# Attention, two MoE layers on one core: where the first pair's decay sums come from, and when they are spread

**Profiler page.** The page is one execution under the profiler, slowest core; times in us unless marked ns, Lnnn a source line. Parts: engine busy times, 40 slices in busy tenths (PEclk is TensorE's granted clock), DMA queues, the critical chain, the costliest instruction groups (busy, mean ns, idle before and its releaser), DMA issues. The chain is left out here.

```text
span 573.6 us, 9450 instructions
## 1 busy us (share of the span) xinstructions
PE 553.6 (97%) x3634; PEld 501.7 (87%) x3634; DVE 335.2 (58%) x667; ACT 297.4 (52%) x590; POOL 55.7 (10%) x66
## 2 busy tenths in 40 slices
PE   7798999999899999999999999999999999999995
PEld 3486777778799999999999999989999899999994
DVE  4656887886845556574746557486643533344342
ACT  4677777763845446373544547366533334333331
POOL 7113111100451000000000000000000200010002
PEclk8989999999999999999999999999999999999999
DMA  5898562520276262634546252254200100001001
GB/s 134 202 275 178 123 197 83 157 74 2 87 246 222 74 220 75 221 111 184 178 167 221 96 221 74 74 150 144 74 1 0 57 0 2 0 18 39 0 1 55
DMA packets 51246, 63.64 MB, mean 111 GB/s; under 512 B 30529, under 2 KB 30561, under 8 KB 51201
## 3 DMA queue, kind: packets, MB, share of 16 engines
q1 hardware_dynamic: 48304, 57.34, 32.5%
q0 software_dynamic: 1520, 4.77, 2.3%
q10 hardware_dynamic: 1376, 0.92, 0.7%
HBM read 58.25 MB, written 4.77 MB: 110 GB/s over the span
## 5 line engine op out<-in xcount | busy, mean ns | idle before, releaser
L284 DVE TENSOR_TENSOR slot<-stage,slot 128x1024 fp32r<-128x1024 f32 x80 | 95.7, 1222 | 19.6 <-ACT slot L277 19.6
L997 ACT ACTIVATE act_t<-ps,half 128x384 f32<-128x384 f32 x48 | 27.9, 581 | 108.9 <-PE ps L790 108.9
L277 ACT ACTIVATE slot<-stage 128x1024 fp32r<-128x1024 f32 x80 | 81.6, 1052 | 1.9 <-DMA stage<-in_moe_w_out_dram 1.9
L1300 DVE SCALAR_TENSOR_TENSOR act_t<-act_t 128x384 f32<-128x384 f32 x48 | 26.8, 558 | 91.1 <-ACT act_t L997 91.1
L728 PE MATMUL ps<-xe,slot 128*128 128x288 f32 x256 | 75.3, 294 | 0.7 <-issue 0.7
L728 PE MATMUL ps<-hid,slot 128*128 128x288 f32 x256 | 75.6, 295 | 0.0
L729 PE MATMUL ps<-hid,slot 128*128 128x288 f32 x256 | 75.6, 295 | 0.0
L729 PE MATMUL ps<-xe,slot 128*128 128x288 f32 x256 | 75.6, 295 | 0.0
L730 PE MATMUL ps<-hid,slot 128*128 128x288 f32 x256 | 75.3, 294 | 0.0
L730 PE MATMUL ps<-xe,slot 128*128 128x288 f32 x256 | 75.3, 294 | 0.0
L958 ACT ACTIVATE hid<-ps 128x288 fp32r<-128x288 f32 x64 | 26.5, 415 | 91.0 <-PE ps L730 89.8
(11 more groups left out here) (170 smaller groups left out, 1048.1 us busy)
## 6 DMA issues: line engine op xcount, KB each, us to landing
stage<-in_moe_w_dram SPq DMA_DIRECT2D x32, 1024.0 KB, 5.3
cb<-c_scratch SPq DMA_DIRECT2D x7, 576.0 KB, 4.1
stage<-in_moe_w_in_dram SPq DMA_DIRECT2D x6, 512.0 KB, 3.8
stage<-in_moe_w_out_dram SPq DMA_DIRECT2D x6, 512.0 KB, 3.7
x_sorted<-x_scratch SPq DMA_DIRECT2D x9, 258.0 KB, 4.5
q_nat<-in_q_dram SPq DMA_DIRECT2D x16, 128.0 KB, 2.7
v_nat<-in_v_dram SPq DMA_DIRECT2D x16, 128.0 KB, 4.3
cb<-c_scratch SPq DMA_DIRECT2D x14, 144.0 KB, 4.4
```

The lines of the kernel that those rows point to most:

```text
L277: nc.scalar.activation(s[:, 0, at], stages[n_buf][:, at], ACT.Copy).then_inc(w_hi, 1)
L284: nc.vector.tensor_tensor(s[:, 1, at], stages[stage_of(g)[0]][:, at], s[:, 0, at].bitcast(F32), ALU.subtract).then_inc(w_lo, 1)
```

**Old kernel.**

| | us |
|---|---|
| median of 3 runs | 574.15 (572.37 to 575.91) |
| the profiled execution's own time | 575.39 |
| its span (what the profile shows) | 573.6 |
| lies around the span (575.39 - 573.6) | 1.8 |

**Patch.** Pair 0 no longer has a path of its own. The load of 576 KB is gone. The small load of all 16 heads comes first on ScalarE's queue, is clamped, logged and summed at once, and the result is written to `c_dram` before the loads of pair 1 are issued. For pair 0 TensorE spreads rows 0 and 1 of `fl` over the partitions: a product whose stationary operand is a column of the identity repeated 128 times, and whose moving operand is `fl[0:2, 0, a:b]` (`spread_sums`), first the columns 0 to 256 of each head (banks 4 and 5), and behind `score(1)` the columns 256 to 576. ScalarE copies head 0 and VectorE head 1 to `cb` (both in a `first_sums`). The maxima of step 0 wait for the first part, those of step 2 for the second.

With it go these edits: the copies of q and k of pair 0 are cut in two and shared, q by ScalarE and k by VectorE, with semaphores of their own (`q0_sb`, `k0_sb`), so that `score(0)` needs only the first 256 columns; the 8 products of ones before `score(0)` are gone, the 4 behind `score(1)` stay; the transposes of pair 1 move one step later (steps 1 and 2 in place of 0 and 1); ScalarE runs a logarithm of one column as soon as it can, and its load of the exponential's table follows the real logarithm; SP issues the last piece of k of pair 0, and `load_decay(1)` ahead of `load_pair(2)`.

```diff
             load_pair(0)
-            sp.wait_ge(f0_in, 16)
+            sp.wait_ge(f_steps, 3)
+            sp.dma_start(c_dram[:, :], fl[:, 0, :]).then_inc(c_out, 16)
             sp.wait_ge(qk_in[0], 112)
             load_pair(1)
             load_v(0)
-            sp.wait_ge(f_steps, 3)
-            sp.dma_start(c_dram[:, :], fl[:, 0, :]).then_inc(c_out, 16)
-            load_pair(2)
             sp.wait_ge(c_out, 16)
             load_decay(1)
+            load_pair(2)
             load_v(1)
             load_chunk(sp, 0)
...
+            def spread_sums(a, b):
+                for hd in range(2):
+                    last = mm(bank(4 + hd, b - a), ident[0:2, hd:hd + 1].to_broadcast([2, P]), fl[0:2, 0, a:b], start=True, stop=True)
+                return last
             spin(14, 2)
             pe.wait_ge(masks, 1)
+            pe.wait_ge(f_steps, 3)
+            spread_sums(0, 256).then_inc(c0_ps, 1)
             pe.wait_ge(zeros, 4)
             pe.wait_ge(qk_in[0], 112)
             transposed(0, 0)
             transposed(0, 1)
-            spin(8, 4)
             score(0)
             score(1)
+            pe.wait_ge(c0_a, 1)
+            pe.wait_ge(c0_v, 1)
+            spread_sums(256, S).then_inc(c0_ps, 1)
             for n in range(STEPS + 1):
                 p, t = divmod(n, NT)
                 if n == 0:
-                    spin(4, 5)
+                    pe.wait_ge(q0_sb, 2)
+                    spin(4, 6)
...
-                if t == 0 and more:
+                if t == (1 if p == 0 else 0) and more:
...
-            act.dma_start(cb[:, 0, 0:2, :], f[0, 0:2, :].partition_broadcast(P)).then_inc(f0_in, 16)
             act.dma_start(fl[:, 0, :], f.rearrange("b h s -> (b h) s")).then_inc(f_in, 16)
-            load_keys(act, 0)
-            act.wait_ge(f0_min, 1)
-            A.activation(ot[:, :, 0:S], cb[:, 0, 0:2, :], ACT.Ln).then_inc(f0_log, 1)
+            load_keys_full(act, 0)
+            act.wait_ge(cols, 2)
+            A.activation(rowsum[:, 1, 0, 0:1], rowsum[:, 1, 0, 0:1], ACT.Ln).then_inc(f_log, 1)
             act.wait_ge(f_steps, 2)
             A.activation(fl[:, 1, :], fl[:, 0, :], ACT.Ln).then_inc(f_log, 1)
-            act.wait_ge(cols, 2)
+            act.wait_ge(f_log, 1)
             A.activation(rowsum[:, 1, 0, 0:1], rowsum[:, 1, 0, 0:1], ACT.Exp).then_inc(f_log, 1)
+            def first_sums(a, b):
+                act.wait_ge(c0_ps, 1 if a == 0 else 2)
+                A.activation(cb[:, 0, 0, a:b], bank(4, b - a), ACT.Copy).then_inc(c0_a, 1)
+            first_sums(0, 256)
+            act.wait_ge(qk_ps, 1)
+            for a, b in ((0, 256), (256, QT)):
+                A.activation(q_t[:, 0, a:b], bank(6, b - a, a), ACT.Copy, scale=-float(D) ** -0.5).then_inc(q0_sb, 1)
...
             for u, hd in units(0):
                 exponent(0, u, hd)
+            first_sums(256, S)
...
-            dve.wait_ge(f0_in, 16)
-            V.tensor_scalar(cb[:, 0, 0:2, :], cb[:, 0, 0:2, :], 1.0e-4, 1.0, ALU.max, ALU.min).then_inc(f0_min, 1)
             dve.wait_ge(f_in, 16)
             V.tensor_scalar(fl[:, 0, :], fl[:, 0, :], 1.0e-4, 1.0, ALU.max, ALU.min).then_inc(f_steps, 1)
             dve.wait_ge(f_steps, 2)
-            dve.wait_ge(f0_log, 1)
-            for hd in range(2):
-                V.tensor_tensor_scan(cb[:, 0, hd, :], ones, ot[:, hd, 0:S], 0.0, ALU.mult, ALU.add).then_inc(f0_sum, 1)
+            dve.wait_ge(f_log, 2)
+            V.tensor_tensor_scan(fl[:, 0, :], ones[0:BH], fl[:, 1, :], 0.0, ALU.mult, ALU.add).then_inc(f_steps, 1)
+            first_sums(0, 256)
+            dve.wait_ge(qk_ps, 2)
+            for a, b in ((0, 256), (256, S)):
+                V.tensor_copy(k_t[:, 0, a:b], bank(2, b - a, a)).then_inc(k0_sb, 1)
...
             for u, hd in units(0):
                 maximum(0, u, hd)
-            dve.wait_ge(f_log, 1)
-            V.tensor_tensor_scan(fl[:, 0, :], ones[0:BH], fl[:, 1, :], 0.0, ALU.mult, ALU.add).then_inc(f_steps, 1)
+            first_sums(256, S)
```

More of the change, by code:

```diff
@@ L331, in load_pair @@
                 if p >= 1:
-                    load_keys(sp, p)
+                    load_keys_full(sp, p)
+                load_keys_last(sp, p)
             def load_decay(p):
@@ L519, in score @@
                 p, t = divmod(n, NT)
-                if t == 0:
-                    pe.wait_ge(qk_sb, 2 * p + 2)
+                if n in (0, 2):
+                    pe.wait_ge(q0_sb, n // 2 + 1)
+                    pe.wait_ge(k0_sb, n // 2 + 1)
+                if t == 0 and p >= 1:
+                    pe.wait_ge(qk_sb, 2 * p)
                 if n >= 1:
@@ L888, in _ @@
                     cut_hi(*EARLY_HI[n])
-                if t <= 1 and p + 1 < PAIRS:
-                    qk_copy(p + 1, t)
+                j = t - 1 if p == 0 else t
+                if j in (0, 1) and p + 1 < PAIRS:
+                    qk_copy(p + 1, j)
                 if t in (1, 2) and p >= 1:
@@ L1039, in maximum @@
                 if p == 0 and t == 0:
-                    dve.wait_ge(f0_sum, hd + 1)
+                    dve.wait_ge(c0_a if hd == 0 else c0_v, 1)
+                elif p == 0 and t == 2:
+                    dve.wait_ge(c0_a if hd == 0 else c0_v, 2)
                 elif p == 0 and t == LAST:
```

38 lines of the change are left out of this document (23 added, 15 removed).

**Effect.** Run time went down by 0.57%.

| | before | after |
|---|---|---|
| median of 13 runs each, us | 574.15 (572.01 to 576.13) | 570.46 (569.24 to 575.39) |
| profiled execution: own time / span | 575.39 / 573.6 | 571.51 / 569.7 |

The ratio is 0.9943 (95% interval 0.9920 to 0.9965): 3.7 us faster, where 5.0 were forecast. It is clear of zero, and less than 1%.

A forecast was written before the change was run, and what follows sets the result against it. TensorE, busy 97%, bounds the kernel; only its idle or slow time in the first 45 us can be won. Head and pair 1 gain 7.1 us, cut to 5.0 by pair 2's decay: 574.15 to 569.2, range 566.6 to 572.8.

The forecast's parts named there:

- The chain of f: At the start: small load lands at 3.0 us, then clamp, logarithm and sum of all heads, done at 5.95.
- rival D: At the start: f lands at 5.9 us, transposes run cold; gain 2, so 572 us; chance 0.11.
- The first spread and score(0): TensorE's start: spread takes 1.1 us from 6.0, transposes at full clock, score(0) at 9.0, 3.9 us earlier.
- just when TensorE's spin ends: At the start: the sum of f is ready at 5.95 us as TensorE's spin ends (5.99), so waiting costs nothing.
- The second spread: Behind score(1): spreading 2 x 320 columns takes 1.3 us; score(2) comes 4.7 after score(0), giving back 1.1 us.
- rival B: Pair 2 starts when its decay lands, but the clock falls in that hole; gain 3.8, so 570.4 us; chance 0.22.
- The shift at pair 1: The chain of work arrives at pair 1 2.8 us earlier (2.0 to 3.2), asking for its decay at 22.9.
- Pair 1's decay: Loads issued from 12.2 us instead of 19.93, landing at 19.3; removes the 1.33 us hole and 1.18 of slow clock.
- Pair 2's decay is what is late next: Asked for at 37.6 us, lands at 39.7; pair 2 starts 5.0 earlier, with a 2.1 us hole in VectorE.
- Rival C: At pair 2: the train of loads is faster and no hole is left; gain 7.1, so 567.0 us; chance 0.13.
- Routing, experts and dense block follow unchanged: After attention: no load is waited for, so the 5.0 us gained at pair 2 stays to the end.
- Rival E: At pair 2: weights push its decay back to 44.67, a 7 us hole and clock fall; 575.4 us; chance 0.04.

The follow-up runs named there:

- e2: Kernel before plus only the early sum of all heads and pair 1's decay loaded ahead of pair 2; 571.85 us, ratio 0.9938.
- e1: The change with q and k of pair 2 loaded ahead of pair 1's decay again; 571.89 us, ratio 0.9941.
- e7: The change with six more products of ones in the routing stage, ahead of the selection of tile 4; 570.90 us, ratio 0.9934.
- e9: The change with the second and third megabyte of expert weights loaded behind pair 2's decay and v; 571.57 us, ratio 0.9948.
- e12: The change's new start alone, with the loads held back to where the kernel before had them; 574.98 us, ratio 1.0022.
- e5: Kernel before with the second and third megabyte of expert weights loaded behind pair 2's decay and v; 573.27 us, ratio 0.9965.
- e8: e2 with the second and third megabyte of expert weights loaded behind pair 2's decay and v; 571.35 us, ratio 0.9941.
- e10: The change with two products of ones added ahead of score(0) and two behind it; 571.20 us, ratio 0.9942.
- e4: The change with 11 products of ones at the start in place of 14; 573.60 us, ratio 0.9959.
- e11: The change with second spread ahead of score(0), two products of ones behind it, six in routing, weights behind pair 2's decay and v; 570.20 us, ratio 0.9912.
- e3: The change with the second spread (columns 256 to 576) moved ahead of score(0); 570.12 us, ratio 0.9892, 4 runs.

**Why the prediction was right or wrong.**

Right in kind: faster, by less than 1%, 569.2 said and 570.46 measured, inside the range. The path that it named for the gain, the earlier train of loads, is the one that e2 shows. By its steps:

- **The chain of f** (sum at 5.95) came as worked out; the load took 2.4 us to land (3.0 was the landing taken, 3.2 it was). The rival D is out, and with it the drain behind a table load that the Trainium skill (ScalarE: Activation LUTs, What ACT_TABLE_LOAD costs) would add: the load from 2.42 to 3.70 is followed by an activation at 3.71. (In the prediction's own terms that drain would have put the sum 1.4 us later, not 1.1.)
- **The first spread and score(0)**, 9.0 said: 10.08 in the change's profile, 9.03 to 9.40 in four others (e1, e7, e9, e12). The price of the spread (1.12 for 1.1) and the full clock of the transposes (0.77 and 0.71) were right. What failed is "just when TensorE's spin ends": those 14 products end between 5.9 and 7.2 in the profiles of the new start. In the change they took 6.11 us, 0.44 each, and so never reached the pace of full clock (0.26 each in the four of the kernel before); in e7 they took 4.85.
- **The second spread**, 1.1 us back: the product took 1.34 (1.3 said). score(2) came 4.86 to 6.34 after score(0) (4.7 said). The missing term is the clock, which fell in four of five such starts. I had priced a fall behind holes of DMA waits only (rival B), not in a stretch in which TensorE is busy with two-row products, scores of 128 columns and pauses of 0.6.
- **The shift at pair 1.** It was to be asked for at 22.9, 2.8 us earlier than before; it was asked for at 25.06, 0.7 earlier (25.72 before, without its hole). 1.1 of the missing 2.1 is score(0), the rest the clock between 13.8 and 17.2. The comparison itself leaned on one execution: in the earlier trace rows the transposes had run at half clock and score(0) stood at 12.91; in e2, e5 and e8 the same start had it at 11.4. Against that the new start is worth nothing reliable at pair 1 (24.15 the old, 23.05 to 25.8 the new), and e12 shows no gain in the time either; what it is worth, 1.4 us, shows only with the early loads and in executions without a fall. This is the step that failed, and it did not cost the forecast much only because the next step did not need it.
- **Pair 1's decay**: issued at 12.31 (12.2 said), landed after 5.7 us and not 7.1, hole gone, clock of pair 1 kept. e2, which has this and not the new start, has the gain.
- **Pair 2's decay is what is late next**: it decides in quick executions of the change (e7: 1.31 us of hole) and in e2 (3.04), not in its own profile, where the maximum was due at 39.61 and the decay had landed at 38.9. That 39.61 falls beside the predicted 39.7 is luck, two errors that cancel: the chain was 2.0 later than said, the landing 0.8 earlier, so that no hole was left and the chain's own end took its place. Rival C (no hole) had the mechanism of this execution, not its size.
- **"Routing, experts and dense block follow unchanged"**: not so. The routing stage gave back 1.1 of 5.0 us by a fall of the clock in this execution; that is the difference of the spans, 3.9, to the forecast of 5.0. Over all executions the medians differ by 3.7; how many of the missing 1.3 us are routing and how many the start the runs do not separate (e7 and e10 mended one each in a profile and neither in the median).
- **Rival E**, slower by a hole of 7 us: did not happen, pair 2's decay landed 5.7 us earlier than before (38.9 and 44.6). **Rival B** happened in e2, where a hole of 3.04 in VectorE (2.39 in TensorE) went with a fall to half clock, and pair 3 came 1.9 us late.

**What to carry to other kernels.**

Before crediting a shorter chain at the start, ask which load the later stages wait for: here the new start alone gave nothing (1.0022), the loads alone gave a ratio like that of the whole change (0.9938), and what the start adds shows only once the loads are early. Take the products of ones out with care: three fewer at the start cost 3 us in the median. And where times come in steps of the clock, one profile per kernel is one draw: compare medians, compare runs at equal mean clock, and use several profiles of equal code to learn what the code does.

**What the runs showed of the hardware.**

- The granted clock fell, or stayed low, while TensorE counts as busy: in e4 it stayed at half for 12 us (8 to 20) of which 10.8 are busy and the rest are two waits of 0.6; in e11 it fell at 132.7 right behind 3.6 us of products of 64 and 72 columns that follow each other without a pause. The Trainium skill (TensorE: Matmul & The Clock Gate, HAM oscillation) tells of waits that let the clock fall; these two stretches have next to none. Nor are such products enough for a fall: the same ones ran at full clock in six of the fourteen profiles (before, the change, e1, e2, e7, e12). What decides is not shown.
- The length of an idle of TensorE did not decide either. Idles of 1.15 (e4), 1.76 (before), 1.93 (the change, ahead of 143.51) and 2.39 us (e2) went with a fall. Those of 0.67 (e7), 0.76 (e3), 1.14 and 1.75 (before) did not, nor those of 2.74 and 2.75 ahead of the first transposes in e2 and e8, where 2.59 in the kernel before did.
- Two-row products that spread a row over 128 partitions cost as much as full-height ones of as many columns: 1.12 us for two of 256 columns, where one of 128 rows and 512 columns took 1.13 (at 20.93 in the change) and two 64-row products of 256 columns together 0.70. Two of 320 took 1.34.
- The three decay loads of a pair took 5.7 us from first issue to last landing in the change and 7.1 in the kernel before, of the same size.
